# A wait on the third gather before the first loads of w_out, in an attention and two-stage MoE/MLP kernel

### What is the reference?

```python
# last step of the routed layer: one expert per row
out = x.copy()
h = np.maximum(xc[mask] @ w1[e], 0.0)
y[mask] = gate_w[mask, None] * (h @ w2[e])
out[do_compute] = xc + y
...
# dense layer: n_tokens, d_model, d_ff = 2304, 512, 2048
def _moe2_ref(x, w_in, w_out, alpha):
    h = x @ w_in
    g = np.maximum(h, 0.0) + alpha * np.minimum(h, 0.0)
    return (g @ w_out).astype(np.float32)
```

### What was edited?

GpSimd waits for the semaphore of the first chunk's third gather (`CH` is 3) before it goes on to the loads of `w_out`. Everything else stands as it was, the work of every engine and the order on each.

```diff
             gather(0)
+            pool.wait_ge(first_gathered[CH - 1], 16)
             wo_v = w_out.rearrange("(t p) d -> t p d", p=P)
             for t in range(FI + CH):
                 if t >= CH:
                     r = t - CH
                     pool.wait_ge(wo_loaded[r % CH], 16 * (r // CH + 1))
...
                 if t < FI:
                     pool.dma_start(y_out[:, t % CH, :], wo_v[t]).then_inc(wo_loaded[t % CH], 16)
```

### What does the profiler show before the change?

One profiled execution on the slowest core, in us unless ns is written; L12 is line 12 of the kernel. 1 busy time (PEld: TensorE's weight loads), 2 busy tenths in 40 slices (PEclk: granted clock), 3 DMA queues, 4 the chain that ended last, 5 costly groups with the idle time before them and its releaser, 6 DMA issues.

```text
span 843.8 us, 15165 instructions
## 1 busy us (share of the span) xinstructions
PE 801.0 (95%) x5137; PEld 701.3 (83%) x5138; DVE 444.0 (53%) x934; ACT 257.3 (30%) x621; POOL 257.7 (31%) x191
## 2 busy tenths in 40 slices
PE   6899999999489999999589999999999999999997
PEld 5687787786379999899479899989989999999996
DVE  4678778777846234244545643434443434444332
ACT  5465566565433322134211121121111112112111
POOL 7778777773011151113378610010000001000000
PEclk9999999999779999999879999999999999999999
DMA  7788888974839646167432120010002002001001
GB/s 159 194 218 224 233 224 213 238 217 120 266 114 322 238 162 223 40 237 278 161 122 84 38 75 0 0 41 34 0 0 75 0 0 75 0 0 38 1 1 38
DMA packets 94474, 99.16 MB, mean 118 GB/s; under 512 B 63984, under 2 KB 65136, under 8 KB 93936
## 3 DMA queue, kind: packets, MB, share of 16 engines
q1 hardware_dynamic: 85792, 70.89, 29.4%
q0 software_dynamic: 4208, 14.95, 5.9%
q10 hardware_dynamic: 4448, 13.01, 4.3%
HBM read 64.78 MB, written 20.19 MB: 101 GB/s over the span
## 4 chain that ended last, share of the span: by engine, by line
PE 91%; DVE 4%; DMA 2%; SPq 1%; issue 1%; ACT 0%; POOL 0%; DVEq 0%; POOLq 0%
PE bank L996 24%; PE bank L1007 23%; PE bank L946 11%; PE bank L960 9%; PE bank L816 5%; PE bank L804 5%; PE bank L827 4%; PE bank L851 2%; PE bank L797 2%; PE bank L770 2%; PE bank L833 1%; PE bank L984 1%; PE bank L933 1%; PE bank L806 1%; DMA u_sb<-y_slots,from_i 1%
## 5 line engine op out<-in xcount | busy, mean ns | idle before, releaser
L1528 DVE TENSOR_SCALAR g_sb<-bank,alpha_sb 128x384 f32<-128x384 f32 x96 | 59.3, 618 | 216.5 <-PE bank L996 216.4
L1187 ACT CAST g_hi<-g_sb 128x384 fp32r<-128x384 f32 x96 | 49.5, 515 | 321.8 <-DVE g_sb L1530 321.8
L996 PE MATMUL bank<-u_hi,wi_hi 128*128 128x384 f32 x384 | 130.5, 340 | 1.4 <-DVE u_lo L1501 1.4
L996 PE MATMUL bank<-u_hi,wi_lo 128*128 128x384 f32 x384 | 130.4, 339 | 0.0
L996 PE MATMUL bank<-u_lo,wi_hi 128*128 128x384 f32 x384 | 129.9, 338 | 0.0
L1007 PE MATMUL bank<-wo_lo,g_hi 128*128 128x512 f32 x285 | 112.6, 395 | 0.0
L1007 PE MATMUL bank<-wo_hi,g_hi 128*128 128x512 f32 x285 | 111.7, 392 | 0.8 <-DVE g_lo L1534 0.8
L1007 PE MATMUL bank<-wo_hi,g_lo 128*128 128x512 f32 x285 | 112.3, 394 | 0.0
L1075 ACT ACTIVATE p_sb<-bank,neg_max 128x128 f32<-128x128 f32 (+2 forms) x144 | 79.4, 552 | 66.9 <-DVE neg_max L1227 63.5
L946 PEld LDWEIGHTS bank<-rows_t,w_sb 128*128 128x128 f32 x832 | 96.7, 195 | 2.6 <-DVE rows_t L1445 1.5
L946 PE MATMUL bank<-rows_t,w_sb 128*128 128x128 f32 x832 | 96.9, 278 | 1.1 <-DVE rows_t L1445 1.1
(11 more groups left out here) (176 smaller groups left out, 1204.7 us busy)
## 6 DMA issues: line engine op xcount, KB each, us to landing
w_sb<-in_moe_w_dram ACTq DMA_DIRECT2D x6, 2048.0 KB, 8.3
w_sb<-in_moe_w_dram SPq DMA_DIRECT2D x6, 2048.0 KB, 10.2
qk_t<-qk_t SPq DMA_DIRECT2D x30, 288.0 KB, 3.4
w_sb<-in_moe_w_dram SPq DMA_DIRECT2D x16, 512.0 KB, 4.5
qk_t<-qk_t SPq DMA_DIRECT2D x34, 144.0 KB, 2.5
v_nat<-in_v_dram SPq DMA_DIRECT2D x32, 128.0 KB, 2.5
y_out<-in_moe_w_out_dram POOLq DMA_DIRECT2D x16, 256.0 KB, 2.9
out_dram<-y_out SPq DMA_DIRECT2D x16, 256.0 KB, 2.7
```

Of the source, the lines that this page charges most:

```text
L996: last = pe.matmul(dst, w[:, j, P * f:P * f + P], u[:, j, :], start=z == 0, stop=z == len(terms) - 1)
L1528: dve.tensor_scalar(g, a, 0.0, alpha_sb[:, f:f + 1], ALU.min, ALU.mult).then_inc(neg_done, 1)
```

### How long did it take before?

| what | value |
|---|---|
| time, median of 3 runs | 849.06 us (846.29 to 849.66) |
| profiled execution | 845.68 us, its span 843.8 us |
| PE busy | 801.0 us, 95% |
| DVE busy | 444.0 us, 53% |
| ACT busy | 257.3 us, 30% |
| POOL (GpSimd) busy | 257.7 us, 31% |
| gathers by L718 | 18, of 941 / 946 / 1896 ns (min, median, max) on POOL |

### What happened to the run time?

About level: a run takes 0.25% less time than it did.

The changed kernel took 845.16 us (median of 8 runs, 844.1 to 846.24) against 846.9 us for the kernel before (846.29 to 849.66): a ratio of 0.9975, 95% interval 0.9965 to 0.9985, so 2.1 us less with 1.3 to 3.0 us as bounds (the two medians are 1.7 us apart). The 849.06 us that the prediction starts from was the median of three runs of the kernel before; over eight runs, those three among them, it is 846.9.

The account below looks back on a forecast made before the run. The prediction took the last layer's start to be bound by a chain of waits through the third gather, with TensorE idle. It summed 849.06 - 1.0 = about 848.1 us, the phase shift adding nothing, range 845.5 to 850.5 us.

Parts of the forecast that it names:

- the sum: Whole kernel: 849.06 us less 1.0 us gives about 848.1 us, with 0.93 chance of a change within 0.5%.
- the microsecond ahead of the first matmul: Start of last layer: third gather lands near 422.9 us, VectorE is busy until 423.05, so about 1.0 us comes off.
- the shift of GpSimd's work against VectorE's: Second chunk's row operations beside w_out splits: moved some 3 us, near one loop period; same overlap, within 1 or 2 us.
- The gather's delay: First chunk's third gather: 4.94 us to VectorE's start, median gather 3.8 us; difference taken for contention with three w_out loads.
- w_out was said never to be late: First w_out slice: split 1.7 to 3.1 us later, by 430.3 us at the latest; TensorE first wants it at 436.23.
- The point it started from: Whole kernel before the change: 849.06 us, from which the forecast subtracts 1.0 us.

### Why was the prediction right about the mechanism and short on the size?

The change made the kernel 0.25% faster (0.22% when timed a third time; about 2 us of 847), where 1.0 us, about 0.1%, was forecast. The main cause is that the three loads of w_out no longer run beside the third gather of the first chunk, on which TensorE, idle at that point, waits: the first matmul of the last layer came 10.9 to 11.0 us after the first gather's issue in three traces of the changed kernel, and 11.8 to 12.1 us after it in two traces without it (the kernel before, and the same with a wait that holds nothing back, which took 0.9998 of the time of the kernel before). That is 0.9 us of the 1.7 us by which, in these traces, TensorE comes sooner to its transposes for the second chunk, where all of w_out has been split.

The step that failed is the sum. It took the microsecond ahead of the first matmul for the whole gain, put the shift of GpSimd's work against VectorE's at zero, and had no term at all for TensorE's clock. The runs showed 2.1 us in place of 1.0; in the traces another 0.8 us is gained behind the first matmul, and the clock is the term that fits it.

- **The gather's delay was taken for contention with the loads, to go with the wait.** Right. It landed in 4.1 to 4.2 us instead of 4.9 to 5.2. With the loads moved to SyncE's queue it still took 5.4 us and the kernel ran at 1.000 of the time before; with one load beside it it took 4.5 us. It is the loads' traffic, not GpSimd's queue.
- **Of that, 1.0 us was said to reach TensorE, since VectorE is busy with the first tile's low part until just before.** Right: 0.9 us. In one trace of the changed kernel the chain goes round the third gather altogether, through the second one and VectorE's unbroken work, and a wait that holds the loads back 3.2 us longer gained no more (0.9982 of the time before).
- **w_out was said never to be late, at 3 us of delay.** Right; with 3 us more it was not late either.
- **GpSimd's splits were said to shift against VectorE's work by about a period of their loop, so that the same overlap comes back, "within 1 or 2 us either way"; the sum put this at zero.** Near enough on average, and luck in any one execution. The splits moved by 2.4 us against TensorE's slices in the first trace of the changed kernel. The stall of TensorE behind VectorE's three operations on the second chunk's rows was missing in that trace and there in the two others (0.83 and 0.85 us, against 0.80 and 0.84 without the change). Delaying GpSimd's splits alone, with the loads as before, took that stall away, brought one of 0.87 us ahead of the first projection, and took 0.9997 of the time before.
- **TensorE's clock was left out of the sum.** It is at half (0.50 granted) when the layer starts, behind 9 us in which TensorE did nothing and 7 us with no more than twelve transposes, and each 128x384 matmul then starts 0.32 us after the last instead of 0.17 to 0.18. Without the change 17 and 19 matmuls ran so, with it 19, 9 and 10. At 0.15 us each the means (18 and 12.7) are 0.8 us apart, the size of what was missed. This is not the chance of three traces: 14 of 28 timed executions of the changed kernel have the mean granted clock of the two that rose early (0.978), and none of 104 of the kernel before; an early rise behind a start of the program with a longer slow clock would not show in this count, in either kernel. Ten slow matmuls fewer in half of the executions are 0.7 us on average, an estimate from these counts. And with TensorE kept busy by work of no use ahead of the layer, so that the clock was at 1.00 from the first matmul, the change was worth 0.8 us and not 2.1 (0.9944 of the time before against 0.9954).
- **The point it started from.** It was the three runs' median, 849.06 us, and not the 846.9 us of eight runs; the forecast ratio was 0.9989, and that start alone puts the likeliest time 2 us too high. With either error alone the time would have been inside the range of 845.5 to 850.5 us; with both it was 0.3 us below it.

What is shown is the gather's part, by traces with the loads held back, not held back, and partly held back, and that the loads' traffic is the reason. The clock's part is shown as to its size only roughly: 0.8 us against 2.1 us has wide intervals, and with the row operations moved away as well the two kernels differ by 1.3 us in time, with intervals too wide to tell 0.9 from 2.1. By single traces the pairs with TensorE kept busy are 1.8 and 2.2 us apart, of which 1.2 and 1.4 us lie ahead of the first matmul and 0.8 and 0.9 us are a stall ahead of the first projection that the change does not have. So how the second microsecond divides between clock and stalls stays open. Why the clock rises sooner is not shown by a run of its own either; what the traces show is that it did so whenever the first matmul came 10.6 us or less after the clock had fallen (three traces) and never where it came 11.0 us or more after it (ten).

### What carries over to other kernels?

Where an engine idles on one small transfer, hold back the bulk loads that nobody needs yet until that transfer has landed: the wait cost GpSimd 3.5 us that it had to spare, and gave back about 2 us. Loads put ahead of the transfer gained less, because the work that they set free ran beside VectorE's critical operations; it is not only the bytes but also what their arrival starts that must stay out of the way. And a stretch in which TensorE waits costs twice, once for the wait and once for the slow matmuls behind it: filling that wait with work of no use on top of the change was worth about as much again or more (3 us by the traces, 2.6 us by the times, 0.9944 against 0.9975).

### What did the runs show of the hardware beyond that?

The delay of an indirect gather of 128 rows by 256 KB loads is graded: 4.0 to 4.3 us with none beside it, 4.5 us beside one load, 4.9 to 5.6 us beside three, from GpSimd's queue or from SyncE's. VectorE operations with two inputs in SBUF stretch when GpSimd splits a tile at the same time: one of 0.55 us took 1.64, two of 0.75 us took 3.56 together. The rise of TensorE's clock came at very different points in three executions of the changed kernel (after 3.1 us of matmuls in two, after 6.1 us in the other), about 1.5 us of spread in one and the same kernel.

The start of the whole program has such a spread too, in every kernel alike: in the first 60 us the clock was at half for 3.4 us in 12 of the 18 traces and for 6.8 us in the other six, and in those six the last layer began 1.5 us later on average. Two single executions are therefore best compared from a common event just ahead of the change, as is done here from the first gather, and not by their spans.
